# Final stage: separate instruction orders for three engines over the first six V tiles, four PSUM banks for these tiles, and the root table loaded earlier

### What is the reference?

```python
def _moe_ref(x, w_tok1, w_tok2, w_ch1, w_ch2):
    xt = x.transpose(0, 2, 1)
    h = np.maximum(xt @ w_tok1, 0.0) @ w_tok2
    u = x + h.transpose(0, 2, 1)
    h2 = np.maximum(u @ w_ch1, 0.0) @ w_ch2
    return u + h2

def _moe2_ref(x, w_in, w_spatial, b_spatial, w_out):
    h = np.maximum(x @ w_in, 0.0)
    u, v = h[..., :d_ff // 2], h[..., d_ff // 2:]
    mu = np.mean(v, axis=-1, keepdims=True)
    var = np.mean((v - mu) ** 2, axis=-1, keepdims=True)
    v_n = (v - mu) / np.sqrt(var + 1e-06)
    v_s = np.einsum('ts,bsd->btd', w_spatial, v_n) + b_spatial[None, :, None]
    return (u * v_s) @ w_out
```

### What does the change do?

The list of batch 0 is replaced by three, one for each engine. The steps become smaller: for VectorE `a` (statistics, mean, variance) and `b` (reciprocal, normalization) of one tile, for ScalarE `v` (eviction), `r` (root), `h` (high part) and `u`, for GpSimd `l` (low part) and `x`. The six V tiles of batch 0 use four banks (4 to 7) in turn, batch 1 stays with two. One Sqrt of a constant into an unused place is put on ScalarE right behind attention, so that the table is loaded there. Batch 1's order of work and all later steps are kept.

```diff
@@ -408,8 +408,13 @@
         def order(text):
 
             return [(kind, int(i)) for kind, i in text.split()]
-        ORDER = order("w0 v0 x0 s0 v1 x1 s1 v2 x2 s2 v3 x3 s3 v4 s4 v5 s5 s6 u0 u1 u2 u3")
-        ORDER_V1 = order("v0 s0 v1 s1 v2 s2 v3 s3 v4 s4 v5 s5 s6")
+        ACT_ORDER = order("v0 r0 v1 x0 h0 r1 v2 h1 r2 v3 x1 h2 r3 v4 h3 r4 v5 h4 r5 u0 h5 u1 x2 u2 x3 u3")
+        DVE_ORDER = order("a0 x0 b0 a1 b1 a2 x1 b2 a3 b3 a4 b4 a5 b5 x2 x3")
+        POOL_ORDER = order("x0 l0 l1 x1 l2 l3 l4 l5 x2 x3")
+
+        def v_bank(n):
+
+            return 4 + (n % 4 if n < NT else n % 2)
         WSP_EARLY = {8: (WSP, WSP + 1), 9: (WSP + 2, WSP + 3), 10: (WSP + 4,), 11: (WSP + 5,)}
         WSP_LATE = (WSP + 6, WSP + 7, WSP + 8)
         assert NT == 6 and DB == 4 and GB == 4 and NCH == 3 and WSP_LATE[-1] == WSP_END - 1 and WSP_HALF == WSP + 5
@@ -569,14 +574,15 @@
             for c in range(NCH - 1):
                 for d in range(DB):
                     x2_lo_part(c, d, d)
-            for b in range(B):
-                for kind, i in (ORDER if b == 0 else ORDER_V1):
-                    if kind == "s" and i > 0:
-                        vn_lo_part(b, i - 1)
-                    if kind == "x":
-                        x2_lo_part(NCH - 1, i, X2_LAST[i])
-                    if b == 0 and kind == "u":
-                        split_lo(pool, WSP_END + i)
+            for kind, i in POOL_ORDER:
+                if kind == "x":
+                    x2_lo_part(NCH - 1, i, X2_LAST[i])
+                if kind == "l":
+                    vn_lo_part(0, i)
+            for s in range(WSP_END, WO_END):
+                split_lo(pool, s)
+            for t in range(NT):
+                vn_lo_part(1, t)
 
 
         @block.scalar
@@ -643,6 +649,7 @@
                        .then_inc(a_ptc, 1)
 
             act.wait_ge(attention_done, 1)
+            act.activation(std[:, 0, 1:2], ident[:, 0:1], ACT.Sqrt)
 
             for n in range(B * TB):
                 b, tb = divmod(n, TB)
@@ -681,21 +688,17 @@
 
             def v_tile(b, t):
                 n = b * NT + t
-                if t < NT:
-                    act.wait_ge(vv_ready, n + 1)
-                    if n == 0:
-                        act.wait_ge(h2_ready, FB * NCH)
-                        act.wait_ge(ring_lo, 2 * B * DB + FB * NCH)
-                    wait(act, vn_lo, n - 2)
-                    act.activation(V32[:, n % 3, :], ps[:, 4 + n % 2, :], ACT.Relu).then_inc(vv_relu, 1)
+                act.wait_ge(vv_ready, n + 1)
+                if n == 0:
+                    act.wait_ge(h2_ready, FB * NCH)
+                    act.wait_ge(ring_lo, 2 * B * DB + FB * NCH)
+                wait(act, vn_lo, n - 2)
+                act.activation(V32[:, n % 3, :], ps[:, v_bank(n), :], ACT.Relu).then_inc(vv_relu, 1)
 
             def v_std(b, t):
                 n = b * NT + t
-                if t < NT:
-                    act.wait_ge(vv_var, n + 1)
-                    act.activation(std[:, t % 2, 1:2], std[:, t % 2, 0:1], ACT.Sqrt).then_inc(vv_std, 1)
-                if t > 0:
-                    vn_hi_part(b, t - 1)
+                act.wait_ge(vv_var, n + 1)
+                act.activation(std[:, t % 2, 1:2], std[:, t % 2, 0:1], ACT.Sqrt).then_inc(vv_std, 1)
 
             def vn_hi_part(b, t):
                 n = b * NT + t
@@ -738,16 +741,17 @@
                 for t in range(NT // 2):
                     y_tile((2 * b + half) * (NT // 2) + t)
 
-            for kind, i in ORDER:
+            for s in WSP_LATE:
+                split_hi(act, s)
+            for kind, i in ACT_ORDER:
                 if kind == "v":
                     v_tile(0, i)
-                if kind == "s":
+                if kind == "r":
                     v_std(0, i)
+                if kind == "h":
+                    vn_hi_part(0, i)
                 if kind == "x":
                     x2_hi_part(NCH - 1, i, X2_LAST[i])
-                if kind == "w":
-                    for s in WSP_LATE:
-                        split_hi(act, s)
                 if kind == "u":
                     u_block(0, 0, i)
             g_part(0, 0)
@@ -757,8 +761,10 @@
             for t in range(NT):
                 v_tile(1, t)
                 v_std(1, t)
+                if t > 0:
+                    vn_hi_part(1, t - 1)
             y_tile(NT // 2)
-            v_std(1, NT)
+            vn_hi_part(1, NT - 1)
             for o in range(NT // 2 + 1, NT):
                 y_tile(o)
             u_part(1, 0)
@@ -988,28 +994,33 @@
             for c in range(NCH):
                 chunk(c)
 
-            def v_tile(b, t):
-
-                n, m = b * NT + t, b * NT + t - 1
-                this, prev = t < NT, t > 0
-                cur, old = t % 2, (t - 1) % 2
-                if this:
-                    dve.wait_ge(vv_relu, n + 1)
-                    dve.bn_stats(stats[:, :], V32[:, n % 3, :]).then_inc(ln_chain, 1)
-                if prev:
-                    dve.wait_ge(vv_std, m + 1)
-                    dve.reciprocal(std[:, old, 2:3], std[:, old, 1:2]).then_inc(ln_recip, 1)
-                if this:
-                    dve.wait_ge(ln_chain, 2 * n + 1)
-                    dve.bn_aggr(mean_var[:, cur, :], stats[:, :]).then_inc(ln_chain, 1)
-                if prev:
-                    dve.wait_ge(ln_recip, m + 1)
-                    dve.tensor_scalar(V32[:, m % 3, :], V32[:, m % 3, :], mean_var[:, old, 0:1], std[:, old, 2:3],
-                                      ALU.subtract, ALU.mult).then_inc(vv_norm, 1)
-                if this:
-                    dve.wait_ge(ln_chain, 2 * n + 2)
-                    dve.tensor_scalar(std[:, cur, 0:1], mean_var[:, cur, 1:2], 1e-06, None, ALU.add)\
-                       .then_inc(vv_var, 1)
+            def v_stats(b, t):
+
+                n = b * NT + t
+                dve.wait_ge(vv_relu, n + 1)
+                dve.bn_stats(stats[:, :], V32[:, n % 3, :]).then_inc(ln_chain, 1)
+
+            def v_mean(b, t):
+                n = b * NT + t
+                dve.wait_ge(ln_chain, 2 * n + 1)
+                dve.bn_aggr(mean_var[:, t % 2, :], stats[:, :]).then_inc(ln_chain, 1)
+
+            def v_var(b, t):
+                n = b * NT + t
+                dve.wait_ge(ln_chain, 2 * n + 2)
+                dve.tensor_scalar(std[:, t % 2, 0:1], mean_var[:, t % 2, 1:2], 1e-06, None, ALU.add)\
+                   .then_inc(vv_var, 1)
+
+            def v_recip(b, t):
+                n = b * NT + t
+                dve.wait_ge(vv_std, n + 1)
+                dve.reciprocal(std[:, t % 2, 2:3], std[:, t % 2, 1:2]).then_inc(ln_recip, 1)
+
+            def v_norm(b, t):
+                n = b * NT + t
+                dve.wait_ge(ln_recip, n + 1)
+                dve.tensor_scalar(V32[:, n % 3, :], V32[:, n % 3, :], mean_var[:, t % 2, 0:1], std[:, t % 2, 2:3],
+                                  ALU.subtract, ALU.mult).then_inc(vv_norm, 1)
 
             def g_part(b, half):
                 for f in range(GB):
@@ -1028,20 +1039,33 @@
                     dve.tensor_tensor(gT[1][:, f, :], gate[:, n % 2, :], gT[0][:, f, :].bitcast(F32),
                                       ALU.subtract).then_inc(g_lo, 1)
 
-            for kind, i in ORDER:
-                if kind == "v" or (kind, i) == ("s", NT):
-                    v_tile(0, i)
+            for s in WSP_LATE:
+                split_lo(dve, s)
+            for kind, i in DVE_ORDER:
+                if kind == "a":
+                    v_stats(0, i)
+                    v_mean(0, i)
+                    v_var(0, i)
+                if kind == "b":
+                    v_recip(0, i)
+                    v_norm(0, i)
                 if kind == "x":
                     x2_part(NCH - 1, i, X2_LAST[i])
-                if kind == "w":
-                    for s in WSP_LATE:
-                        split_lo(dve, s)
-                if kind == "u":
-                    split_hi(dve, WSP_END + i)
+            for s in range(WSP_END, WO_END):
+                split_hi(dve, s)
             g_part(0, 0)
             g_part(0, 1)
             for t in range(NT + 1):
-                v_tile(1, t)
+                if t < NT:
+                    v_stats(1, t)
+                if t > 0:
+                    v_recip(1, t - 1)
+                if t < NT:
+                    v_mean(1, t)
+                if t > 0:
+                    v_norm(1, t - 1)
+                if t < NT:
+                    v_var(1, t)
             g_part(1, 0)
             g_part(1, 1)
 
@@ -1199,9 +1223,9 @@
                 if n == 0:
                     wait_pieces(pe, LATE_END, LATE_END + DB)
                 pe.wait_ge(x2_lo, 2 + DB * min(NCH, (b * S + (t + 1) * P + CH - 1) // CH))
-                wait(pe, vv_relu, n - 1)
+                wait(pe, vv_relu, n - (3 if n < NT else 1))
                 for kb in range(DB):
```

(2 more changed lines are left out.)

### Where does the old version spend its time?

The page is one execution under the profiler, slowest core; times in us unless marked ns, Lnnn a source line. Parts: engine busy times, 40 slices in busy tenths (PEclk is TensorE's granted clock), DMA queues, the critical chain, the costliest instruction groups (busy, mean ns, idle before and its releaser), DMA issues.

```text
span 483.4 us, 6895 instructions
## 1 busy us (share of the span) xinstructions
PE 464.8 (96%) x2616; PEld 395.5 (82%) x2616; DVE 181.4 (38%) x493; ACT 156.8 (32%) x416; POOL 118.0 (24%) x137
## 2 busy tenths in 40 slices
PE   4999999999999999999999999997799999999997
PEld 3677777789888888888888888885699898899985
DVE  6677777236312113411115112335654044204230
ACT  5878887247210001300003101314412213412111
POOL 7898333224122321400003000003550002400000
PEclk9999999999999999999999999999889999999999
DMA  8955462026121111000000001030000100100002
GB/s 304 386 203 203 162 229 109 24 64 197 62 71 43 45 46 42 0 0 1 0 1 0 1 0 43 23 93 27 2 0 1 43 23 0 45 22 1 0 37 94
DMA packets 13906, 32.04 MB, mean 66 GB/s; under 512 B 1585, under 2 KB 3377, under 8 KB 13873
## 3 DMA queue, kind: packets, MB, share of 16 engines
q1 hardware_dynamic: 13584, 30.88, 18.9%
q10 hardware_dynamic: 288, 0.72, 0.4%
HBM read 28.44 MB, written 3.15 MB: 65 GB/s over the span
## 4 chain that ended last, share of the span: by engine, by line
PE 89%; ACT 3%; DVE 3%; DMA 3%; issue 1%; SPq 0%; ACTq 0%; DVEq 0%
PE ps L386 25%; PE ps L388 25%; PE ps L387 25%; PE ps L1052 5%; PE ps L1067 5%; PE ps L1095 4%; DMA kk<-in_k_pairs 2%; PE ps L1155 1%; DVE stats L998 1%; DMA qT<-in_q_pairs 1%; ACT V L690 1%; ACT prob L600 1%; DVE xsum L972 1%; ACT Vn_h L705 1%; DVE xsum L969 1%
## 5 line engine op out<-in xcount | busy, mean ns | idle before, releaser
L981 DVE SCALAR_TENSOR_TENSOR R_l<-ps,R_h 128x512 fp32r<-128x512 f32 x36 | 24.9, 692 | 131.9 <-ACT R_h L676 131.9
L676 ACT ACTIVATE R_h<-ps 128x512 fp32r<-128x512 f32 x36 | 21.4, 595 | 131.6 <-PE ps L388 131.6
L560 POOL TENSOR_TENSOR UT_l<-xsum,UT_h 128x512 fp32r<-128x512 f32 x12 | 16.3, 1362 | 140.0 <-ACT UT_h L667 140.0
L600 ACT ACTIVATE prob<-prob,neg_max 128x256 f32<-128x256 f32 (+1 forms) x96 | 46.0, 480 | 12.6 <-DVE neg_max L825 12.5
L825 DVE CUSTOM_DVE_ANT_0 prob<-ps,bias 128x256 f32<-128x256 f32 (+1 forms) x96 | 32.9, 399 | 16.9 <-PE ps L1067 16.9
L386 PE MATMUL ps<-R_h,wc2a 128*128 128x512 f32 x96 | 37.3, 389 | 0.0
L387 PE MATMUL ps<-R_l,wc2a 128*128 128x512 f32 x96 | 37.3, 389 | 0.0
L388 PE MATMUL ps<-R_h,wc2a 128*128 128x512 f32 x96 | 37.3, 389 | 0.0
L1067 PE MATMUL ps<-kk,qT 64*128 64x256 f32 (+1 forms) x192 | 27.1, 404 | 6.7 <-DMA qT<-in_q_pairs 5.2
L388 PE MATMUL ps<-wsp_h,Vn_l 128*128 128x384 f32 x96 | 32.1, 334 | 0.0
L386 PE MATMUL ps<-wsp_h,Vn_h 128*128 128x384 f32 x96 | 32.1, 334 | 0.0
(11 more groups left out here) (148 smaller groups left out, 1120.1 us busy)
## 6 DMA issues: line engine op xcount, KB each, us to landing
vv<-in_v_pairs SPq DMA_DIRECT2D x8, 704.0 KB, 4.2
kk<-in_k_pairs SPq DMA_DIRECT2D x7, 704.0 KB, 7.0
staged<-in_moe_w_ch SPq DMA_DIRECT2D x19, 256.0 KB, 3.0
out<-out_sb SPq DMA_DIRECT2D x12, 256.0 KB, 2.0
qT<-in_q_pairs SPq DMA_DIRECT2D x7, 384.0 KB, 5.6
staged<-in_moe_w_spatial SPq DMA_DIRECT2D x9, 256.0 KB, 2.7
staged<-in_moe_w_in SPq DMA_DIRECT2D x8, 256.0 KB, 2.6
staged<-in_moe_w_tok SPq DMA_DIRECT2D x6, 256.0 KB, 9.4
```

The costliest lines, as they stand in the source:

```text
L560: pool.tensor_tensor(u, xsum[:, i % 2, :], UT[0][:, d, bass.ds(c * CH, CH)].bitcast(F32), ALU.subtract).then_inc(x2_lo, 1)
L600: act.activation(p, p, ACT.Exp, bias=neg_max[:, i % 2, u, h:h + 1], scale=-1.0, accum_out=den[:, n % 2, j, u, h:h + 1]).then_inc(probs_rea ...
L676: act.activation(R[0][:, f % 3, :], ps[:, 4 + f % 4, :], ACT.Relu).then_inc(ring_hi, 1)
L981: dve.scalar_tensor_tensor(out=R[1][:, f % 3, :], in0=ps[:, 4 + f % 4, :], scalar=0.0, in1=R[0][:, f % 3, :].bitcast(F32), op0=ALU.max, op ...
```

### How long did it take before?

| what | value |
|---|---|
| median of 3 runs | 485.63 us (485.2 to 485.97) |
| the profiled execution: its time, its span | 485.23 us, 483.4 us |
| TensorE (PE) busy | 464.8 us, 96% of the span |
| VectorE (DVE), ScalarE (ACT), GpSimd (POOL) busy | 181.4, 156.8, 118.0 us |
| mean granted TensorE clock | 0.993 |
| PE's share of the chain that ended last | 89% |

### What happened to the run time?

Run time went down by 2.3%.

The kernel took 474.33 us (474.14 to 475.81), against 485.41 us before in the same series: ratio 0.9768, 95% interval 0.9748 to 0.9789, so 11.1 us less. The forecast was 474.8 us.

A forecast was written before the change was run, and what follows sets the result against it. TensorE was taken to bound the kernel, held back by ScalarE's evictions. Cutting the 32.35 us from first V eviction to spatial product to about 21.6 us saves 10.8 us: 485.6 - 10.8 = 474.8 us, range 473.8 to 477.5.

The forecast's parts named there:

- The sum: First V eviction to spatial product: five more V tiles and four U blocks take about 21.6 us, 10.8 us less.
- Idle time costs twice because of the clock: First part of the final stage: after TensorE's waits (3.9 us for V, 2.7 for U) the granted clock falls to 0.66.
- Four banks as the reason that V no longer waits: V tiles: two banks cause 3.9 us of waits; with four, tile 4 waits only for tile 0.
- The table load as part of the gain: Second V eviction: the 1.28 us load delaying it moves to where ScalarE waits for TensorE.
- U's first eviction about 1.5 us ahead of need: U blocks: normalizations no longer stand behind a late eviction, so U's first eviction comes about 1.5 us before needed.
- The strongest other side, the chain with the x2 sums slipping: VectorE, ScalarE, GpSimd chain slips; U or spatial product waits at low clock, gain vanishes, 486.5 us; chance of slower 0.03.
- Everything behind shifts whole: Stages after this one are TensorE's and move earlier by the full 10.8 us.

### Why was the prediction right?

The main cause of the gain is the three instruction orders. With them alone, two banks and the table load left in the stage, the kernel took 474.41 us, against 474.33 us with the whole change and 485.41 us before. In the old common list ScalarE evicted a V tile behind a root, a high part and, for most tiles, a piece of x2, for which it waited for VectorE; and it evicted U behind the last of them all. Two rounds of ScalarE in the kernel before, and the starts of TensorE's sixth V tile and of the next block:

```profile
338.36 0.57 ACT L690 ACTIVATE V<-ps 128x512 f32<-128x512 f32 x1
...
342.14 0.63 ACT L667 ACTIVATE UT_h<-xsum 128x512 fp32r<-128x512 f32 x1 [3.20 <-DVE xsum L972]
...
343.29 0.58 ACT L690 ACTIVATE V<-ps 128x512 f32<-128x512 f32 x1
```

```profile
339.08 0.47 PE L386 MATMUL ps<-wi_h,UT_h 128*128 128x512 f32 x1 [1.93 <-ACT V L690]
...
343.50 0.33 PE L386 MATMUL ps<-UT_h,wi_h 128*128 128x384 f32 x1
...
350.52 0.69 PE L386 MATMUL ps<-UT_h,wi_h 128*128 128x384 f32 x1 [2.70 <-ACT U L712]
```

One V eviction follows the other after 4.93 us, 3.20 us of them a wait for VectorE's x2 sum. TensorE needs 2.72 us for a V tile, and so it ended up waiting for evictions, wherever they were. "The stage" in what follows is the distance from the first V eviction to TensorE's first matmul of the spatial product.

- **The sum: right.** It set the stage without waits and at full clock at 21.6 us; it is 21.75, as against 32.35 before. Two small errors nearly cancel in it: a V tile takes 2.72 and not 2.67 us, but TensorE begins the second tile at 323.33 us, 0.2 us before the first is evicted. The 10.6 us can be read from the trace of the kernel before: 6.6 us of waits; the V tile that began at 339.08 took until 343.50, 4.42 us for 2.72; the last two U blocks took from 350.52 to 356.10, 5.58 us for 4.2. That is 6.6 + 1.7 + 1.4 = 9.7 us. The remaining 0.9 us lies around the four waits: at each, the distance between TensorE's two matmuls is about 0.17 us longer than the counted wait and one matmul's step, and behind the first two, whose tiles are not counted above, the first matmul takes 0.1 us more.
- **Idle time costs twice because of the clock: right in kind, less in size.** The lower clock took 3.1 us beside 6.6 us of waits, about half as much again. The prediction read a granted clock of 0.66 between 350 and 355 us; that is a mean: it was 0.50 until about 353 us and full behind that. The lower level came with the longest waits, 1.93 and 2.70 us in the kernel before. Behind its 1.53 us wait, and behind 1.58 us in the kernel with two x2 pieces moved, the clock stayed full. The Trainium skill, "TensorE: Matmul & The Clock Gate", Part 1, says that the clock has two levels, 1.2 and 2.4 GHz, and falls to the lower one when the engine idles; the trace with four banks alone agrees, with a granted clock of 0.50 in the stretch behind a 9.0 us wait.
- **Four banks as the reason that V no longer waits: wrong, and without effect on the sum.** The prediction put the waits for V down to two banks and named "with four banks tile 4 waits only for tile 0". With two banks and the new orders there is no wait either, since ScalarE evicts a tile before TensorE has finished the next one. The sum asked only that no wait be left, whichever part removed it, and so it held. Four banks in the old order only moved the time: waits for V went from 3.9 us to none, the wait for U grew from 2.7 to 9.0 us, and the kernel took 486.17 us (ratio 1.0002, 0.9978 to 1.0025). The banks let TensorE run ahead; they did not make the chain of the other engines shorter, and TensorE next needed the end of that chain. The Trainium skill, "Perfetto Trace Analysis", Matmul Optimizations, advises using all eight PSUM banks; going from two to four for these tiles gave nothing here.
- **The table load as part of the gain: only half right.** In the old order it was on the path: loaded early and nothing else, the stage is 1.15 us shorter (483.98 us, ratio 0.9952, 0.9930 to 0.9974). With the new orders it fits into ScalarE's idle time between the first two V tiles and is worth nothing. The parts' worths do not add up, because each was measured against another path.
- **U's first eviction about 1.5 us ahead of need: less than that.** In the kernel after it runs from 339.90 to 340.37 us, and the third U block, which needs its bank, starts at 341.12: 0.75 us behind its end, 1.22 us behind its start. Two of VectorE's normalizations took 1.4 and 1.5 us here (below), where the longest took 0.95 us before; that this makes the difference was not tested.
- **The strongest other side, the chain with the x2 sums slipping: it can happen, at a far smaller price than forecast.** With VectorE's old list under the new ones of ScalarE and GpSimd, the first U eviction comes at 342.16 instead of 339.90 us and TensorE waits 1.4 us; but the clock stays full and the kernel takes 476.27 us, not the 486.5 us of the forecast.
- **Everything behind shifts whole: right.** The stage is 10.60 us shorter and the span 10.8; the other 0.2 us is the stage's start, 323.53 instead of 323.75 us.

What stays open: how ScalarE's order and GpSimd's share their part, as they were changed together; what VectorE's order is worth by itself, as its old list was run only under new ones of the others; and which of ScalarE's moves, V ahead of the high parts or U ahead of the last one, is worth how much.

### What carries over to other kernels?

Where several engines follow one common list, look whether the evictions that free the bottleneck engine stand behind waits for others; if so, give each engine a list of its own in which what the bottleneck needs comes as soon as it is ready. More buffers in front of a chain that is too slow on average moved the wait here to the next thing that the chain delivers. Before crediting a part of a change, run it alone and run the change without it: here two of the three parts were worth nothing beside the third.

### What did the hardware show?

Where GpSimd's subtraction has begun first, the normalization on VectorE (SBUF to SBUF) does not end until shortly after it. VectorE's and GpSimd's rows in the timeline of the kernel after:

```profile
328.74 1.53 DVE L1022 TENSOR_SCALAR V<-V,mean_var,std 128x512 f32<-128x512 f32 x1
...
332.97 0.55 DVE L1022 TENSOR_SCALAR V<-V,mean_var,std 128x512 f32<-128x512 f32 x1
...
335.00 1.44 DVE L1022 TENSOR_SCALAR V<-V,mean_var,std 128x512 f32<-128x512 f32 x1
```

```profile
328.69 1.31 POOL L571 TENSOR_TENSOR Vn_l<-V,Vn_h 128x512 fp32r<-128x512 f32 x1
331.02 1.29 POOL L571 TENSOR_TENSOR Vn_l<-V,Vn_h 128x512 fp32r<-128x512 f32 x1 [1.02 <-ACT Vn_h L708]
333.60 1.30 POOL L565 TENSOR_TENSOR UT_l<-xsum,UT_h 128x512 fp32r<-128x512 f32 x1 [1.29 <-ACT UT_h L674]
334.86 1.29 POOL L571 TENSOR_TENSOR Vn_l<-V,Vn_h 128x512 fp32r<-128x512 f32 x1
```

At 332.97 GpSimd is idle, and the normalization takes 0.55 us. At 328.74 and 335.00 GpSimd has just begun, and VectorE ends 0.27 and 0.29 us after GpSimd does (330.27 after 330.00, 336.44 after 336.15), 1.53 and 1.44 us in all. The Trainium skill, "SBUF — State Buffer", section "SBUF: two separate sides", says that the two engines share a pair of ports, which for some kinds of VectorE instruction the one that starts first holds to its end while the other is blocked entirely; these rows agree. The new orders pack the two engines closer and meet this more: four of the six normalizations took over 0.8 us, 5.75 us for all six; before it were three of six, 4.39 us in all, the longest 0.95 us.
